# Token mix as four tiles and a pair with slot-wise handover of z, theta between the mix's steps, one angle operation on ScalarE

**Profile.** How to read it: one execution, slowest core, us unless ns; L and a number is a source line. 1 busy time by engine, 2 the same in 40 slices (tenths; PEclk the granted TensorE clock), 3 DMA queues, 4 the chain that set the end, 5 groups by cost and what they waited for, 6 DMA issues and landing times.

```text
span 972.9 us, 26177 instructions
## 1 busy us (share of the span) xinstructions
PE 894.3 (92%) x10579; PEld 852.1 (88%) x10579; DVE 602.9 (62%) x941; ACT 479.1 (49%) x841; POOL 504.3 (52%) x460
## 2 busy tenths in 40 slices
PE   2689999999999987799898897989999999999998
PEld 2579989989998976799898897989999999999998
DVE  4879999989999865977629359155342333333421
ACT  3669888988898855643314224044232232222220
POOL 5779999999999842664326235232321222213110
PEclk9979999999999997799999999999999999999999
DMA  7412122212221211320200201251101101011000
GB/s 222 131 36 67 42 63 68 68 41 63 68 68 36 68 68 66 111 93 9 90 1 16 81 0 40 81 176 43 50 9 41 25 32 40 16 32 49 9 17 25
DMA packets 36529, 54.99 MB, mean 57 GB/s; under 512 B 6096, under 2 KB 32976, under 8 KB 36432
## 3 DMA queue, kind: packets, MB, share of 16 engines
q1 hardware_dynamic: 36432, 53.59, 17.3%
HBM read 39.42 MB, written 14.16 MB: 55 GB/s over the span
## 4 chain that ended last, share of the span: by engine, by line
PE 67%; DVE 14%; issue 11%; ACT 3%; POOL 3%; DMA 1%; DVEq 0%; SPq 0%; POOLq 0%; ACTq 0%
PE bank L847 11%; PE bank L849 11%; PE bank L848 11%; PE bank L787 4%; PE bank L672 3%; PE bank L707 3%; PE bank L705 3%; PE bank L693 3%; DVE r L1239 3%; PE bank L622 2%; PE bank L645 2%; PE bank L646 2%; DVE turns L1235 2%; PE bank L769 1%; DVE z L1247 1%
## 5 line engine op out<-in xcount | busy, mean ns | idle before, releaser
L1677 ACT ACTIVATE h_hi<-bank 128x384 fp32r<-128x384 f32 x96 | 47.3, 492 | 148.5 <-PE bank L849 148.5
L1364 DVE SCALAR_TENSOR_TENSOR h_lo<-bank,h_hi 128x384 fp32r<-128x384 f32 x96 | 53.3, 557 | 93.7 <-ACT h_hi L1677 93.7
L1087 DVE TENSOR_TENSOR zt<-bank,const 128x512 f16<-128x512 f32 x144 | 98.2, 682 | 11.6 <-PE bank L672 7.7
L847 PE MATMUL bank<-xn_hi,w_hi 128*128 128x384 f32 x288 | 96.4, 335 | 4.2 <-issue 2.6
L847 PE MATMUL bank<-wtok,z 128*128 128x384 f32 x288 | 97.0, 337 | 1.9 <-DVE z L1247 1.4
L1415 ACT ACTIVATE trit<-bank 128x512 f16<-128x512 f32 x144 | 85.5, 594 | 25.8 <-PE bank L707 23.9
L847 PE MATMUL bank<-h_hi,w_hi 128*128 128x384 f32 x288 | 96.3, 334 | 0.0
L849 PE MATMUL bank<-h_hi,w_lo 128*128 128x384 f32 x288 | 96.3, 334 | 0.0
L849 PE MATMUL bank<-wtok,z 128*128 128x384 f32 x288 | 96.3, 334 | 0.0
L848 PE MATMUL bank<-wtok,z 128*128 128x384 f32 x288 | 96.3, 334 | 0.0
L848 PE MATMUL bank<-h_lo,w_hi 128*128 128x384 f32 x288 | 96.3, 334 | 0.0
(11 more groups left out here) (175 smaller groups left out, 2735.4 us busy)
## 6 DMA issues: line engine op xcount, KB each, us to landing
kq<-k_tokens SPq DMA_DIRECT2D x24, 192.0 KB, 2.5
kq<-q_tokens SPq DMA_DIRECT2D x24, 192.0 KB, 3.3
vall<-v_tokens SPq DMA_DIRECT2D x4, 1152.0 KB, 7.9
vraw<-v_tokens SPq DMA_DIRECT2D x24, 192.0 KB, 3.2
x_attention<-y_t SPq DMA_DIRECT2D x24, 192.0 KB, 2.9
xn<-x_attention SPq DMA_DIRECT2D x4, 1152.0 KB, 5.8
x_second<-ut SPq DMA_DIRECT2D x24, 192.0 KB, 1.9
x<-x_second SPq DMA_DIRECT2D x8, 576.0 KB, 4.2
```

Source lines behind the costliest of these rows:

```text
L847: mm(dst, ah, bh, start=(start and k == 0), stop=False)
L1087: v.tensor_tensor(first_half(zt[lv], lv), compact(bank_z, lv), mask, ALU.mult).then_inc(z_sb, 1)
L1364: v.scalar_tensor_tensor(h_lo[:, f, :], banks[2 + f % 3][:, 0:TB], 0.0, h_hi[:, f, :].bitcast(F32), ALU.max, ALU.subtract).then_inc(hlo_ok, 1)
L1677: a_.activation(h_hi[:, f, :], banks[2 + f % 3][:, 0:TB], ACT.Relu).then_inc(hhi_ok, 1)
```

**Starting point.**

- median of three runs: 974.13 us (973.55 to 975.75)
- profiled execution: 974.67 us, span 972.9 us, clock 0.984
- TensorE busy: 894.3 us (92%)
- VectorE busy: 602.9 us (62%)
- ScalarE busy: 479.1 us (49%)
- GpSimd busy: 504.3 us (52%)

**Computes.**

```python
x = attention(q, k, v, beta)         # delta rule, (4, 768, 384) after it
theta = x @ w_theta
zr, zi = x * cos(theta), x * sin(theta)
y = einsum('ts,bsd->btd', w_tok_r, zr) + einsum('ts,bsd->btd', w_tok_i, zi)
u = x + y
x = u + maximum(u @ w_ch, 0)         # all float32, batch 4
# then a normalisation and an MLP of width 1536
out = x + maximum(xn @ w_ch1, 0) @ w_ch2
```

**Change tried.** The output tiles 0 to 3 run together in every batch, one token tile at a time (`mix_four`), with theta 4 and 5 between them. The output tiles 4 and 5 run as a pair, one token tile at a time (`mix_pair`), and each step of the pair frees its slot of z (`z_read`), where z of the next batch waited before for the whole mix. The angle reduction is parted: the first operation (`turn_count`) stays on VectorE, the subtraction of ROUND becomes an activation on ScalarE with a constant bias (`whole_turns`), and three operations stay in `reduce_angle`. The order on all four engines is set anew for the first batch and for the loop. The part behind the loop stays.

```diff
-        half_pi = const[:, 3 * P + 64 * LEVELS:3 * P + 64 * LEVELS + 2]
+        half_pi = const[:, 3 * P + 64 * LEVELS:3 * P + 64 * LEVELS + 3]
...
             def theta(b, o, s):
...
-                wait(pe, trig_dve, b, 5 * NCH, 5 * (NCH * o + s - 1))
+                wait(pe, trig_dve, b, 3 * NCH, 3 * (NCH * o + s - 1))
...
+            def mix_pair(b, s):
+
+                for j in (4, 5):
+                    if s == 0:
+                        wait(pe, ut_ok, b, 2 * DT, j - 3)
+                    x = mix_part(b, 0, j, s, banks[j])
+                    if s == NCH - 1:
+                        x.then_inc(mix_mm, 1)
+                if s < NCH - 1:
+                    x.then_inc(z_read, 1)
+
+            def mix_four(b, o, s):
+
+                if o == 0:
+                    if s == 0:
+                        pe.wait_ge(y_ok, STEPS)
+                    wait_token_lo(pe, 2 * s)
+                    wait_token_lo(pe, 2 * s + 1)
                 for j in range(4):
-                    x = mix_part(0, 0, j, s, banks[4 + j])
+                    if o > 0 and s == 0:
+                        wait(pe, (ut_ok, x2_ok)[j // 2], b, 2 * DT, 5 + j % 2)
+                    x = mix_part(b, o, j, s, banks[4 + j])
                     if s == NCH - 1:
                         x.then_inc(mix_mm, 1)
...
             with pe.Fori(0, B - 1) as b:
                 x_transposed(b, 1, 0)
                 x_transposed(b, 1, 1)
-                mix(b, 0, 4)
+                mix_pair(b, 0)
+                mix_pair(b, 1)
+                mix_pair(b, 2)
                 theta(b, 1, 0)
                 x_transposed(b, 1, 2)
+                mix_pair(b, 3)
                 theta(b, 1, 1)
-                mix(b, 0, 5)
+                mix_pair(b, 4)
+                mix_pair(b, 5)
+                channel(b, 0, 0)
+                theta(b, 1, 2)
+                channel(b, 0, 1)
                 x_transposed(b, 1, 3)
-                theta(b, 1, 2)
+                channel(b, 0, 2)
                 x_transposed(b, 1, 4)
-                channel(b, 0, 0)
+                channel(b, 0, 3)
+                channel(b, 0, 4)
+                channel(b, 0, 5)
+                theta(b, 1, 3)
                 x_transposed(b, 1, 5)
-                theta(b, 1, 3)
-                channel(b, 0, 1)
+                mix_four(b, 1, 0)
                 theta(b, 1, 4)
-                channel(b, 0, 2)
+                mix_four(b, 1, 1)
                 theta(b, 1, 5)
-                mix(b, 1, 0, [0, 1])
-                channel(b, 0, 3)
-                mix(b, 1, 0, [2])
-                channel(b, 0, 4)
-                mix(b, 1, 0, [3])
-                channel(b, 0, 5)
-                mix(b, 1, 0, [4, 5])
-                mix(b, 1, 1)
-                mix(b, 1, 2)
-                mix(b, 1, 3)
+                mix_four(b, 1, 2)
+                mix_four(b, 1, 3)
+                mix_four(b, 1, 4)
+                mix_four(b, 1, 5)
...
+            def turn_count(b, o, s):
+
+                wait(dve, th_mm, b, NCH, NCH * o + s + 1)
+                v.tensor_scalar(turns[:, :], banks[2 + s % 2][:, 0:HD], 0.5 / PI, ROUND, ALU.mult, ALU.add)\
+                    .then_inc(turns_ok, 1)
...
             def reduce_angle(b, o, s):
...
-                v.tensor_scalar(turns[:, :], ps, 0.5 / PI, ROUND, ALU.mult, ALU.add).then_inc(trig_dve, 1)
-                wait(dve, trig_dve, b, 5 * NCH, k + 1)
-                v.tensor_scalar(turns[:, :], turns[:, :], ROUND, None, ALU.subtract).then_inc(trig_dve, 1)
-                wait(dve, trig_dve, b, 5 * NCH, k + 2)
+                wait(dve, whole_ok, b, NCH, NCH * o + s + 1)
                 v.scalar_tensor_tensor(r1[:, :], turns[:, :], -TWO_PI_HI, ps, ALU.mult, ALU.add).then_inc(trig_dve, 1)
...
             with dve.Fori(0, B - 1) as b:
                 x_transposed(b, 1, 0)
                 x_transposed(b, 1, 1)
-                u_transposed(b, 0, 4)
+                turn_count(b, 1, 0)
+                x_transposed(b, 1, 2)
                 reduce_angle(b, 1, 0)
-                x_transposed(b, 1, 2)
+                turn_count(b, 1, 1)
                 reduce_angle(b, 1, 1)
-                u_transposed(b, 0, 5)
+                u_transposed(b, 0, 4, banks[4])
+                z_low(b, 1, 0)
+                u_transposed(b, 0, 5, banks[5])
+                second_x(b, 0, 0)
+                z_low(b, 1, 1)
+                turn_count(b, 1, 2)
+                second_x(b, 0, 1)
+                reduce_angle(b, 1, 2)
                 x_transposed(b, 1, 3)
-                z_low(b, 1, 0)
-                reduce_angle(b, 1, 2)
+                second_x(b, 0, 2)
                 x_transposed(b, 1, 4)
-                z_low(b, 1, 1)
-                x_transposed(b, 1, 5)
-                second_x(b, 0, 0)
-                reduce_angle(b, 1, 3)
-                second_x(b, 0, 1)
-                reduce_angle(b, 1, 4)
-                z_low(b, 1, 2)
-                reduce_angle(b, 1, 5)
-                second_x(b, 0, 2)
-                z_low(b, 1, 3)
                 second_x(b, 0, 3)
                 second_x(b, 0, 4)
+                z_low(b, 1, 2)
+                second_x(b, 0, 5)
+                turn_count(b, 1, 3)
+                x_transposed(b, 1, 5)
+                reduce_angle(b, 1, 3)
...
+            def whole_turns(b, o, s):
+
+                wait(act, turns_ok, b, NCH, NCH * o + s + 1)
+                a_.activation(turns[:, :], turns[:, :], ACT.Identity, bias=half_pi[:, 2:3]).then_inc(whole_ok, 1)
...
             def z_high(b, o, s):
                 wait(act, zf_ok, b, NCH, NCH * o + s + 1)
-                wait(act, mix_mm, b, 2 * DT, 2 * DT * o)
+                if s == NCH - 1:
+                    wait(act, mix_mm, b, 2 * DT, 2 * DT * o)
+                elif o > 0:
+                    wait(act, z_read, b, NCH - 1, s + 1)
                 cast(z[:, s, 0, :, :], zf[s % 2][:, :, :], zhi_ok)
...
             with pool.Fori(0, B - 1) as b:
                 x_lo(b, 1, 0)
                 x_lo(b, 1, 1)
+                x_lo(b, 1, 2)
                 rotated(b, 1, 0)
-                x_lo(b, 1, 2)
                 rotated(b, 1, 1)
+                u_lo(b, 0, 4)
+                u_lo(b, 0, 5)
+                rotated(b, 1, 2)
                 x_lo(b, 1, 3)
                 x_lo(b, 1, 4)
+                rotated(b, 1, 3)
                 x_lo(b, 1, 5)
-                rotated(b, 1, 2)
-                u_lo(b, 0, 4)
-                u_lo(b, 0, 5)
-                rotated(b, 1, 3)
```

More of the change, by code:

```diff
@@ L333, in delta_mix_mlp @@
         trig_dve = sem("trig_dve")
+        turns_ok = sem("turns_ok")
+        whole_ok = sem("whole_ok")
         rabs_ok = sem("rabs_ok")
@@ L339, in delta_mix_mlp @@
         mix_mm = sem("mix_mm")
+        z_read = sem("z_read")
         ut_ok = sem("ut_ok")
@@ L902, in channel @@
                     wait(pe, utlo_ok, b, 2 * DT, 2 * DT * o + DT * (t + 1))
+                if j == 1:
+                    wait(pe, ut_ok, b, 2 * DT, 2 * DT * o + 4)
                 if j >= 2:
@@ L929, in _ @@
             theta(0, 0, 4)
-            mix_four(0)
-            mix_four(1)
+            mix_four(0, 0, 0)
+            mix_four(0, 0, 1)
             theta(0, 0, 5)
[L933 to L936, removed]
+            mix_four(0, 0, 2)
+            mix_four(0, 0, 3)
+            mix_four(0, 0, 4)
+            mix_four(0, 0, 5)
             with pe.Fori(0, B - 1) as b:
@@ L1226, in x_transposed @@
                     .then_inc(xt_ok, 1)
+            def turn_count(b, o, s):
+                wait(dve, th_mm, b, NCH, NCH * o + s + 1)
+                v.tensor_scalar(turns[:, :], banks[2 + s % 2][:, 0:HD], 0.5 / PI, ROUND, ALU.mult, ALU.add)\
+                    .then_inc(turns_ok, 1)
             def reduce_angle(b, o, s):
-                k = 5 * (NCH * o + s)
+                k = 3 * (NCH * o + s)
                 ps = banks[2 + s % 2][:, 0:HD]
-                wait(dve, th_mm, b, NCH, NCH * o + s + 1)
-                v.tensor_scalar(turns[:, :], ps, 0.5 / PI, ROUND, ALU.mult, ALU.add).then_inc(trig_dve, 1)
-                wait(dve, trig_dve, b, 5 * NCH, k + 1)
-                v.tensor_scalar(turns[:, :], turns[:, :], ROUND, None, ALU.subtract).then_inc(trig_dve, 1)
-                wait(dve, trig_dve, b, 5 * NCH, k + 2)
+                wait(dve, whole_ok, b, NCH, NCH * o + s + 1)
                 v.scalar_tensor_tensor(r1[:, :], turns[:, :], -TWO_PI_HI, ps, ALU.mult, ALU.add).then_inc(trig_dve, 1)
-                wait(dve, trig_dve, b, 5 * NCH, k + 3)
+                wait(dve, trig_dve, b, 3 * NCH, k + 1)
                 v.scalar_tensor_tensor(r1[:, :], turns[:, :], -TWO_PI_LO, r1[:, :], ALU.mult, ALU.add)\
                     .then_inc(trig_dve, 1)
-                wait(dve, trig_dve, b, 5 * NCH, k + 4)
+                wait(dve, trig_dve, b, 3 * NCH, k + 2)
                 wait(dve, sc_ok, b, 2 * NCH, max(2 * (NCH * o + s) - 2, 0))
@@ L1271, in _ @@
             x_transposed(0, 0, 3)
```

(99 more changed lines are left out.)

**Forecast.** The prediction took TensorE to set the time between 446 and 645 us, and VectorE to hold the first batch. Sum: 974.1 - 8 (three loop passes) - 1.5 (first batch) = 964.6 us, range 957 to 972.

**Outcome.** About level: a run takes 0.39% less time than it did.

The changed kernel takes 971.27 us (median of 20, 967.63 to 975.05), the kernel before 974.02 us on the same occasions (median of 20, 969.38 to 978.12). The ratio is 0.9961, 95% interval 0.9947 to 0.9975: faster by about 3.8 us by the ratio, 2.75 us by the medians. The forecast was 9.5 us: 964.6 us, with a range of 957 to 972. The time lies just inside the range; the gain is less than half of the forecast.

What follows compares the result with a forecast made beforehand.

Steps and rivals of the forecast that it cites:

- The loop's term: Loop passes: TensorE's 5.5 us of waits get other matmuls to stand behind; 2.7 us gained a pass, 8 us for three.
- the waits left over: Loop: TensorE still waits 1 to 4 us a pass, channel tiles 2 to 4 behind angle 2, theta 3 behind rotated 2.
- the subtraction that leaves VectorE: Loop: VectorE loses the 0.485 us subtraction, 2.9 us a pass; idle ScalarE gets it at about 0.52 us.
- The first batch's term: First batch: VectorE, busy 17.6 and 19.6 of 20 us, holds it; six subtractions less bring 1.5 us.
- The other side: Loop: ScalarE round trip lengthens angles, stalling channel 3 to 5 and theta 3; 7.5 us together, 981 us; chance of slower 0.09.

**Why the prediction was wrong.**

**The loop's term was right.** The prediction gave the new order 2.7 us a pass, 8 us for three passes, because TensorE's 5.5 us of waits a pass would get other matmuls to stand behind. The passes went from 64.9 to 62.4 us, 7.5 us for three. The places that it named for the waits left over were those that came: three before channel tiles 2 to 4, 0.9 us at most, on VectorE's additions (2.1 us in all) and 1.1 us before theta 3 on GpSimd's xt_lo. It put the first behind angle 2 on VectorE; only that of tile 4 was, the other two stood behind z's second parts.

**What it made the loop's gain of was only half right.** Beside the order it named the subtraction that leaves VectorE, 2.9 us a pass. With the subtraction put back on VectorE in the loop a pass took 62.45 us and TensorE had the same waits, so the order made the gain and the move nothing that shows.

**The first batch's term had the wrong sign, and this is the step that failed.** The prediction argued from VectorE's busy share (17.6 and 19.6 of 20 us) that six subtractions less would bring 1.5 us. The first batch took 3.9 us more: 58.4 us from TensorE's first transposes of x to the first loop pass, where it had taken 54.5. No run shows a gain of 1.5 us there in any order. With VectorE's and ScalarE's first batch put back as it was, and the loop as changed, that stretch took 54.5 us and the kernel 963.4 us, ratio 0.9902 to the kernel before, where the whole change has 0.9961.

**Main cause.** The measured gain is what the loop's order gains, 7.5 us, less what the first batch gives back, 3.9 us; 0.7 us more go behind the loop, where the granted clock was 0.95 in the first 34 us of the MLP's matmuls in the changed kernel's profile and 1.00 before, and 0.2 us come off ahead of the mix. The first batch gives it back because the new lists of ScalarE and VectorE put operations that wait ahead of those that the angle needs. The relieved engine did less and waited more: VectorE's busy time from 400 to 430 us fell from 28.0 to 18.8 us, and TensorE's waits for z rose from 1.4 to 4.3 us. ScalarE's subtraction for tiles 4 and 5 began 3.35 and 2.85 us after its input was ready, since ahead of it stood z_high of the tile before, waiting for GpSimd. That tied each angle to the end of the tile before it. With the three subtractions moved ahead of z_high, still on ScalarE, TensorE's waits for z fell from 4.3 to 0.8 us, and the ratio was 0.9922. Part of that fall is due to a slower TensorE in that execution, which waits less: against an execution of the changed first batch in which TensorE was busy as long (49.5 us), the waits fell from 2.9 to 0.8 us and the stretch from 58.9 to 56.4 us.

**A second place adds to it.** VectorE stood 4.7 us at a split of w_tok that waited for its load, with the angle of tile 3 behind it. Moving that one operation took TensorE's wait for z from 0.8 to nothing with ScalarE's order mended, and from 2.2 to 0.6 us with the subtraction on VectorE. By the times it may count for as much as ScalarE's order: moving it with the subtraction on VectorE took the ratio from 0.9964 to 0.9905. With both places mended and the subtraction on ScalarE the stretch took 53.7 us and the kernel 964.3 us, ratio 0.9909. That is near the 964.6 us forecast for the change, but not by the forecast's sum: the stretch is 0.8 us shorter than before the change only because TensorE's busy time in it was 2.2 us less, at a granted clock of 0.91 where it had been 0.86; its waits were 7.6 us, against 6.5 before. With the subtraction on VectorE instead and token_lo 6 (that split of w_tok) moved back too, the ratio was 0.9905, and with the old first batch 0.9902. So taking the subtraction off VectorE shows no gain in the first batch even in a good order; the intervals would hide one of up to some 4 us in the time, and the waits do not point to one.

**The other side was named in the wrong place.** The prediction's strongest case against itself was that the round trip to ScalarE lengthens each angle and stalls theta and the channel tiles in the loop. The mechanism came, in the first batch. Its cost was not the trip, an activation of 0.60 us, but the queue ahead of it. The changed kernel's code had both lists to read, z_high 3 ahead of whole_turns 4 and token_lo 6 ahead of reduce_angle 3, and the walk that the prediction made through the loop was not made through the first batch.

**What stays open.** The profiles give the whole change -3.0 us and the ratio -3.8 us, and for the single edits the intervals are 3 to 7 us wide. How the 3.9 us split between ScalarE's places and token_lo 6 is open: both lie on one chain of waits, the waits come from one profile each, they shrink where TensorE is slow, and the changed kernel with token_lo 6 alone moved was not run. TensorE's wait of 1.7 us for a last step of attention, which VectorE's new list brought and every run with that list shows (1.5 to 1.7 us), was not tested by itself. Nor was the loop's gain parted among the pair with its slots of z, the four tiles together and the places of theta.

**What to carry to other kernels.**

Where an operation is moved to an idle engine, look at what stands ahead of it in that engine's list and what that waits for: idle time is often waiting, and the moved operation inherits it. Walk through every copy of the schedule, the part ahead of the loop as carefully as the loop. A busy share near 100% on the feeding engine does not show that less work there shortens the wait: here its busy time fell by a third and the wait grew. The chain of waits through the last tile says what would.

**What the hardware showed.**

**A GpSimd operation that is running draws out VectorE's.** In the first batch of the kernel before, the same subtraction takes 0.36 us in one place (at 385.44 us) and 1.87 us in another, where a product of GpSimd is running. VectorE's lines, then GpSimd's:

```profile
390.62 1.87 DVE L1235 TENSOR_SCALAR turns<-turns 128x384 f32<-128x384 f32 x1
```

```profile
390.46 1.81 POOL L1840 TENSOR_TENSOR zf<-sincos,xn 128x768 f32<-128x768 f32 x1 [2.09 <-ACT sincos L1563]
```

The subtraction starts 0.16 us after the product and ends 0.22 us after it. The Trainium skill, "SBUF — State Buffer", section "SBUF: two separate sides", says that a GpSimd operation and certain VectorE operations, such as those in a 2-port mode, take a shared pair of ports as an exclusive lock for the whole instruction, and that whichever comes second blocks. The trace agrees: the 1.87 us are the 1.65 us that were left of GpSimd's product and 0.22 us more, somewhat less than the operation's own 0.36 us. This makes moving such an operation to ScalarE attractive on paper. The Trainium skill, "Perfetto Trace Analysis", section "Optimizing Scalar/DVE Operations", says that where VectorE is saturated, offloading some work to ScalarE may make sense. Here it gained nothing that shows: in the loop a pass took 62.40 us with the subtraction on ScalarE and 62.45 us with it on VectorE, and in the first batch, with the waiting operations out of the way, the ratios were 0.9909 and 0.9905.

**TensorE's clock in the first batch differs from run to run of the same instructions.** After TensorE's wait of 3.5 to 4.7 us for the angle, theta's matmuls start every 0.32 us instead of 0.17 in every profile, which is the lower of the clock's two levels; in one they did so already before the wait, and in one only from 1.1 us behind it. The changed kernel and the one with the subtraction on VectorE in the loop have the same first batch; from 16 to 26 us behind the first transposes the granted clock was 0.72 in the one and 0.62 in the other, and from 26 to 36 us 0.94 and 0.87. Both still took 58.4 and 58.9 us, because z's chain and not TensorE set the end there. Where z's chain is mended, the clock shows: 53.7 us at 0.71 and 0.95, 56.4 us at 0.52 and 0.80, though TensorE's waits were shorter in the second (6.9 against 7.6 us).
